# The first two groups of each layer interleaved on the tensor engine, and some block splits moved, in a fused attention and two-layer kernel

**Trace summary.** How to read it: one execution, slowest core, us unless ns; L and a number is a source line. 1 busy time by engine, 2 the same in 40 slices (tenths; PEclk the granted TensorE clock), 3 DMA queues, 4 the chain that set the end, 5 groups by cost and what they waited for, 6 DMA issues and landing times.

```text
span 1131.0 us, 15126 instructions
## 1 busy us (share of the span) xinstructions
PE 1112.3 (98%) x5018; PEld 921.1 (81%) x5018; DVE 877.0 (78%) x1380; ACT 694.8 (61%) x1181; POOL 181.1 (16%) x218
## 2 busy tenths in 40 slices
PE   9999999999999999999999999999999999899998
PEld 8878778887888887888887888888788888688998
DVE  6896987878986678996677897667898666877766
ACT  7855755567765557775566775556776455676222
POOL 4854059500000000000000000000000000000110
PEclk9999999999999999999999999999999999999999
DMA  9859968762237442237452335544233744232652
GB/s 370 272 151 352 316 145 302 219 227 101 87 122 178 143 153 103 86 110 168 149 168 92 97 110 147 163 143 143 78 110 114 163 147 149 75 112 75 158 159 71
DMA packets 142269, 176.10 MB, mean 156 GB/s; under 512 B 92400, under 2 KB 113008, under 8 KB 129392
## 3 DMA queue, kind: packets, MB, share of 16 engines
q0 software_dynamic: 17280, 115.35, 30.6%
q1 hardware_dynamic: 124480, 59.27, 18.8%
q10 hardware_dynamic: 432, 0.52, 0.1%
HBM read 147.98 MB, written 27.13 MB: 155 GB/s over the span
## 4 chain that ended last, share of the span: by engine, by line
PE 90%; DVE 5%; issue 2%; ACT 1%; DMA 1%; SPq 1%; DVEq 0%; ACTq 0%
PE ring L2012 41%; PE out_acc L1989 17%; PE y_acc L1989 16%; PE ring L2163 6%; PE y_acc L2197 2%; PE y_acc L1921 2%; PE ring L2029 2%; PE y_acc L1931 1%; DVE act L1706 1%; PE ring L2179 1%; PE out_acc L2253 1%; DVE h_lo L1506 1%; DMA qk_in<-in_q_dram 1%; PE out_acc L2197 1%; DVE h_lo L1661 0%
## 5 line engine op out<-in xcount | busy, mean ns | idle before, releaser
L2012 PE MATMUL ring<-x_ops,stream 128*128 128x512 f32 x1260 | 308.7, 390 | 0.9 <-DVE w_in L1689 0.9
L2012 PEld LDWEIGHTS ring<-x_ops,stream 128*128 128x128 f32 x1260 | 235.7, 188 | 52.0 <-DVE w_in L1689 3.0
L1108 ACT CAST h_hi<-act 128x512 fp32r<-128x512 f32 x280 | 173.6, 620 | 138.2 <-DVE act L1698 130.7
L2012 PE MATMUL ring<-y_ops,stream 128*128 128x512 f32 x840 | 223.9, 394 | 5.5 <-ACT w_in L1122 2.8
L1661 DVE TENSOR_TENSOR h_lo<-act,h_hi 128x512 fp32r<-128x512 f32 x280 | 196.7, 703 | 13.5 <-ACT h_hi L1108 11.5
L1989 PE MATMUL y_acc<-h_hi,wd 128*128 128x512 f32 x560 | 202.0, 390 | 2.1 <-DVE h_lo L1661 2.1
L868 POOL DMA_DIRECT2D stream<-combined x120 | 64.3, 535 | 852.2 <-PE ring L2012 787.8
L1989 PE MATMUL out_acc<-h_hi,wd 128*128 128x512 f32 x560 | 195.8, 390 | 0.8 <-DVE h_lo L1661 0.4
L2012 PEld LDWEIGHTS ring<-y_ops,stream 128*128 128x128 f32 x840 | 157.2, 189 | 44.9 <-ACT w_in L1122 5.0
L1098 ACT ACTIVATE act<-w_in 128x512 f32<-128x512 f32 x240 | 151.2, 632 | 61.1 <-DVE w_in L1678 53.1
L1989 PEld LDWEIGHTS y_acc<-h_hi,wd 128*128 128x128 f32 x560 | 105.1, 188 | 25.8 <-issue 4.1
(11 more groups left out here) (281 smaller groups left out, 1500.5 us busy)
## 6 DMA issues: line engine op xcount, KB each, us to landing
stream<-combined POOLq DMA_DIRECT2D x100, 1024.0 KB, 5.1
stream<-combined POOLq DMA_DIRECT2D x20, 512.0 KB, 4.2
combined<-wg SPq DMA_DIRECT2D x18, 512.0 KB, 6.3
combined<-y_ops SPq DMA_DIRECT2D x14, 512.0 KB, 6.7
qk_in<-in_k_dram SPq DMA_DIRECT2D x9, 512.0 KB, 8.8
qk_in<-in_q_dram SPq DMA_DIRECT2D x9, 512.0 KB, 10.1
v_in<-in_v_dram SPq DMA_DIRECT2D x72, 64.0 KB, 2.4
combined<-wu SPq DMA_DIRECT2D x8, 512.0 KB, 8.2
```

What stands on the lines that cost most here:

```text
L1108: nc.scalar.copy(h_hi[:, unit_slot(i, k), :], block_at(i, k)).then_inc(unit_hi[k], 1)
L2012: ins = nc.tensor.matmul(part_bank(i, part), streamed(group_base(p) + i, s, w_part, at), made[:, 0 if x_part else 1, OPERAND[part], :], st ...
```

**Old kernel.**

- time, median of 3 runs: 1131.47 us (1131.47 to 1132.72)
- the profiled execution: its own time, its span: 1132.96 us, 1131.0 us
- PE busy: 1112.3 us, 98% of the span
- DVE busy, ACT busy: 877.0 us (78%), 694.8 us (61%)
- PE's share of the chain that ended last: 90%
- PE busy in 80 to 120 us (middle and end of the first tile): 36.28 of 40.00 us, granted clock 0.96
- PE busy in 145 to 165 us (end of the first tile, first groups of pair 1): 18.09 of 20.00 us
- turn of pair 3 with its first two wide groups, 603.3 to 611.9, to 619.8, to 628.9 us: PE busy: 8.51, 7.28, 8.57 us
- the same three stretches: DVE busy: 5.82, 6.99, 8.20 us
- the three wide groups behind them (10.2 us each): DVE busy: 8.93, 8.60, 10.17 us
- turn of pair 5 and the group behind it, 971.0 to 985.4 us: PE busy: 12.97 of 14.40 us, granted clock 0.88

**Computes.**

```python
def _attn_ref(q, k, v, tau):                      # q, k, v: (1, 6016, 256)
    qn = q / (np.linalg.norm(q, axis=1, keepdims=True) + 1e-06)
    kn = k / (np.linalg.norm(k, axis=1, keepdims=True) + 1e-06)
    s = kn.transpose(0, 2, 1) @ qn / tau          # 256 x 256
    a = softmax(s)                                # along the last axis
    return v @ a

def _moe_ref(x, w_gate, w_val, w_out, rms_g):     # 256 -> 1536 -> 256
    xn = x / np.sqrt(np.mean(x * x, axis=-1, keepdims=True) + 1e-06) * rms_g
    g = xn @ w_gate
    return (g / (1 + np.exp(-g)) * (xn @ w_val)) @ w_out

def _moe2_ref(x, w_in, w_out):                    # 256 -> 2048 -> 256
    h = x @ w_in
    return (h - np.tanh(h)) @ w_out

out = _moe2_ref(_moe_ref(_attn_ref(q, k, v, tau), ...), ...)
```

**Patch.** The list below is what the diff holds. On PE, the first two groups of the gated layer of pair 1, and of the wide layer of every pair, go through `two_groups`, in which their products alternate in one order; before, pair 1 did its group 0 alone, and the wide layer had P4 of its first group one place earlier and P5, P6, P3 of the second group among the "down" blocks of the first. ACT's copies of P5 and P6 for the second group move ahead accordingly. In `turn`, PE finishes both sums of y (`down_block` 1 and 0) ahead of x part 1, and DVE makes the low half of block 1 ahead of the product of block 0. In the first tile, weight blocks 5 and 6 (counted from 0) are split one unit earlier (at units 4 and 5 in place of 5 and 6), block 11 right behind the sum of y in place of unit G + 1, the transpose of v is at unit 6 in place of 4 and its split at 8 in place of 7, and DVE makes the low halves of T1, T2 and T3 of the first pair's x behind the tile's last unit.

```diff
@@ -28,11 +28,12 @@
 STAGES = 6
 SLOTS = 3
 EARLY = 4
+BETWEEN = "between"
 RAW_UNITS = 3
 
 FOLDED = 12
 WARM_START, WARM_COLUMNS = 12, 256
-V_TURN_AT, V_SPLIT_AT = 4, 7
+V_TURN_AT, V_SPLIT_AT = 6, 8
 TAKE_AT = 8
 PARTS = 7
 H_RING = 6
@@ -108,7 +109,7 @@
 
 
 
-    LATE = {u: EARLY + 1 + n for n, u in enumerate((5, 6, 8, 9, 10, 11, G + 1, G + 4, G + 5, G + 6, G + 9, G + 12))}
+    LATE = {u: EARLY + 1 + n for n, u in enumerate((4, 5, 8, 9, 10, 11, BETWEEN, G + 4, G + 5, G + 6, G + 9, G + 12))}
     assert EARLY + 1 + len(LATE) == BLOCKS
     WSTAGES = 3
 
@@ -504,19 +505,21 @@
         def use_base(p):
             return (p - 1) * USES
 
+        BOTH_ORDER = ((0, P1), (0, P2), (0, P5), (0, P6), (1, P1), (0, P3), (0, P7), (1, P2), (1, P5), (0, P4),
+                      (1, P6), (1, P3), (1, P7), (1, P4))
         product_at = {}
         for i in range(GROUPS):
-            if i not in (G, G + 1):
-                for n, part in enumerate(PART_ORDER):
-                    product_at[i, part] = i * PARTS + n
-        turned_products = [(G, P1), (G, P2), (G, P5), (G, P6), (G + 1, P1), (G, P3), (G, P7), (G + 1, P2), (G, P4),
-                           (G + 1, P5), (G + 1, P6), (G + 1, P3), (G + 1, P7), (G + 1, P4)]
-        for n, name in enumerate(turned_products):
-            product_at[name] = G * PARTS + n
+            for n, part in enumerate(PART_ORDER):
+                product_at[i, part] = i * PARTS + n
+        for n, (later, part) in enumerate(BOTH_ORDER):
+            product_at[G + later, part] = G * PARTS + n
+        first_at = dict(product_at)
+        for n, (later, part) in enumerate(BOTH_ORDER):
+            first_at[later, part] = n
 
         def products(p, i, part):
 
-            return group_base(p) * PARTS + product_at[i, part] + 1
+            return group_base(p) * PARTS + (first_at if p == 1 else product_at)[i, part] + 1
 
         def unit_count(p, i, k):
 
@@ -1062,6 +1065,7 @@
                         square_x(0, N1)
                 cast_unit(G - 1, ("value", G - 1))
                 sum_y(0, TILE)
+                split_block(LATE[BETWEEN])
                 for d in range(KC):
                     act_e.wait_ge(x_full, 2 * KC + d + 1)
                     copy_x(N2, d, out_acc[:, d, :], TILE)
@@ -1205,8 +1209,12 @@
                     cast_x(LAST, SHORT, 1)
 
             def gated_group(p, i):
-                copy_p1(p, i)
-                copy_p5(p, i)
+                if p > 1 or i != 1:
+                    copy_p1(p, i)
+                    copy_p5(p, i)
+                if p == 1 and i == 0:
+                    copy_u(p, 0)
+                    copy_p1(p, 1)
                 if i > 0:
                     cast_block(p, i - 1, 0)
                 elif p > 1:
@@ -1217,9 +1225,12 @@
                     cast_pair_v(2 * p + 1, TILE if p < PAIRS else SHORT)
                 if i == V_LOW_AT[1] and p < PAIRS:
                     cast_pair_v(2 * p + 2, TILE)
-                copy_u(p, i)
+                if p > 1 or i > 0:
+                    copy_u(p, i)
                 curve_of(p, i, 0, ACT.Silu)
                 curve_of(p, i, 1, ACT.Silu)
+                if p == 1 and i == 0:
+                    copy_p5(p, 1)
                 cast_block(p, i, 1)
 
             def wide_group(p, i):
@@ -1231,9 +1242,11 @@
                     if g > 1:
                         copy_p1(p, i)
                     cast_block(p, i - 1, 2)
-                    copy_p5(p, i)
+                    if g > 1:
+                        copy_p5(p, i)
                     (next_x(p, g) if p < PAIRS else last_x(g))
-                    copy_u(p, i)
+                    if g > 1:
+                        copy_u(p, i)
                 if g == 3:
                     if p < PAIRS:
                         pair_root(p)
@@ -1243,8 +1256,12 @@
                 curve_of(p, i, 0, ACT.Tanh)
                 curve_of(p, i, 1, ACT.Tanh)
                 cast_block(p, i, 0)
+                if g == 0:
+                    copy_p5(p, i + 1)
                 curve_of(p, i, 3, ACT.Tanh)
                 cast_block(p, i, 1)
+                if g == 0:
+                    copy_u(p, i + 1)
                 curve_of(p, i, 2, ACT.Tanh)
                 cast_block(p, i, 3)
                 if g == 0 and p == PAIRS:
@@ -1614,9 +1631,7 @@
                     dve.wait_ge(x_diff, 3)
                     nc.vector.tensor_tensor(x_t4, xt[:, 1, :], x_t2, ALU.subtract).then_inc(x_diff, 1)
                 if f == 14:
-                    low_operand(0, (B21, T1))
-                if f == 15:
-                    low_operand(0, (T2, T3))
+                    low_operand(0, (B21,))
 
             def first_tile():
                 scale_x(0, TILE, 0)
@@ -1653,7 +1669,7 @@
                         split_block(LATE[G + f])
                     first_next(f)
                 low_unit(0, U - 1, TILE)
-                low_operand(0, (B22, T4))
+                low_operand(0, (T1, T2, T3, B22, T4))
 
             def low_block(p, i, k):
                 dve.wait_ge(unit_hi[k], unit_count(p, i, k))
@@ -1734,8 +1750,8 @@
                                         ALU.subtract).then_inc(yop_lo, 1)
 
             def turn(p):
+                low_block(p, G - 1, 1)
                 gate_times_value(p, G - 1, 0)
-                low_block(p, G - 1, 1)
                 low_block(p, G - 1, 0)
                 dve.wait_ge(yop_hi, PARTS * (p - 1) + Y_ORDER.index(B22) + 1)
                 dve.wait_ge(y_copied, 2 * p - 1)
@@ -2038,9 +2054,9 @@
                 pe.wait_ge(c11_ready, n)
                 make_next_x(p, 0)
                 down_block(p, G - 1, 1)
+                down_block(p, G - 1, 0)
                 pe.wait_ge(unit_made[0], n - 1)
                 make_next_x(p, 1)
-                down_block(p, G - 1, 0)
                 if p < PAIRS:
                     pe.wait_ge(c12_ready, n)
                     make_next_x(p, 2)
@@ -2102,23 +2118,19 @@
                     part_6(i)
                     part_3(i)
                     if i == 1:
-                        pe.wait_ge(*(po_turned, outs_base(p) - KC) if p > 1 else (out_turned, KC))
+                        pe.wait_ge(po_turned, outs_base(p) - KC)
                     down_block(p, i - 1, 1)
                     part_7(i)
                     if i == 1:
-                        pe.wait_ge(*(po_turned, outs_base(p)) if p > 1 else (y_ready, KC))
+                        pe.wait_ge(po_turned, outs_base(p))
                     down_block(p, i - 1, 0)
                     part_4(i)
 
                 def behind_wide(i, q, j):
-                    if i != G + 1:
-                        part_1(i)
+                    part_1(i)
                     part_5(i)
-                    if i == G + 1:
-                        pe.wait_ge(yop_lo, PARTS * p)
                     down_half_block(q, j, 0, 0)
-                    if i != G + 1:
-                        part_2(i)
+                    part_2(i)
                     part_6(i)
                     down_half_block(q, j, 0, 1)
                     part_3(i)
@@ -2129,30 +2141,50 @@
                     part_4(i)
                     down_block(q, j, 2)
 
-                arrive(0)
+                def two_groups(i):
+
+                    arrive(i)
+                    part_1(i)
+                    part_2(i)
+                    part_5(i)
+                    part_6(i)
+                    arrive(i + 1)
+                    part_1(i + 1)
+                    part_3(i)
+                    part_7(i)
+                    part_2(i + 1)
+                    part_5(i + 1)
+                    part_4(i)
+                    part_6(i + 1)
+                    part_3(i + 1)
+
                 if p == 1:
-                    for part in (part_1, part_5, part_2, part_6, part_3, part_7, part_4):
-                        part(0)
+                    two_groups(0)
+                    pe.wait_ge(out_turned, KC)
+                    down_block(p, 0, 1)
+                    part_7(1)
+                    pe.wait_ge(y_ready, KC)
+                    down_block(p, 0, 0)
+                    part_4(1)
                 else:
+                    arrive(0)
                     behind_wide(0, p - 1, GROUPS - 1)
-                for i in range(1, G):
+                    arrive(1)
+                    behind_gated(1)
+                for i in range(2, G):
                     arrive(i)
                     behind_gated(i)
                 turn(p)
-                arrive(G)
-                part_1(G)
-                part_2(G)
-                part_5(G)
-                part_6(G)
-                arrive(G + 1)
-                part_1(G + 1)
-                part_3(G)
-                part_7(G)
-                part_2(G + 1)
-                part_4(G)
-                for i in range(G + 1, GROUPS):
-                    if i > G + 1:
-                        arrive(i)
+                two_groups(G)
+                pe.wait_ge(yop_lo, PARTS * p)
```

(8 more changed lines are left out.)

**Effect.** New time over old: 1.004, so close to no change.

The changed kernel takes 1136.41 us (median of 6 runs, 1135.57 to 1136.96) where the kernel before takes 1131.47 us on the same chip: a ratio of 1.004, with a 95% interval of 1.003 to 1.005, so it is slower. The profiled execution took 1136.25 us and has a span of 1134.2 us. That is 3.2 us above the span before; the other 1.7 us of the medians' difference lie between executions, since the profiled one of before (1132.96 us) was itself 1.5 us above its median.

A forecast was written before the change was run, and what follows sets the result against it. PE (98% busy) bounds the kernel, so only idle or slow-clock stretches can be won: 3.4 + 1.4 + 1.6 + 1.2 - 0.6 = 7.0 us, less 0.5 us, giving 1125.0 us from 1131.5; range 1121.0 to 1129.5 us, 8 in 10.

The forecast's parts named there:

- 0.6 us won in the forecast: Five turns: 0.3 us won in each of four full turns, 1.2 us, and 0.6 us lost in pair 5's.
- Removing the wait at 83.78 us in the first tile: First tile: earlier splits of blocks 5, 6 and later transpose of v remove most of PE's 2.27 us wait and slow matmuls: 3.4 us.
- 0.5 us was taken off for new waits: First tile: allowance of 0.5 us for new waits, subtracted from the summed gain of 7.0 us.
- the 1.8 us that the forecast put down to the lower clock: First tile: twelve matmuls behind PE's wait take 4.54 us, against 2.72 us further on; 1.8 us lost at lower granted clock.
- The wait of 1.45 us at 115.74 us: First tile: PE's wait for weight block 11 goes when it is split behind the sum of y: 1.4 us won.
- The start of pair 1: Start of pair 1: two PE waits of 0.85 us each get other work in the new order: 1.6 us won.
- the 5.9 us of the forecast for the whole start: First tile and start of pair 1: gains of 3.4, 1.4 and 1.6 us, less 0.5 us for new waits.
- The full turns: Four full turns: the mixed order's gain less the late y operands' cost leaves 0.3 us won in each, 1.2 us.
- The delay of the y operands: Turns: ACT takes x part 1 before y's second sum; PE makes that part 1.36 us later, delaying y operands as much.
- the win of the mixed order: Turns: PE's waits, such as 0.42 us for the wide layer's first low half, and nearby shortfalls are won: about 2 us.
- The turn of pair 5: Turn of pair 5: it has nothing to cover the late y operands, so 0.6 us is lost.
- The other side: Slower case, 1136.9 us: late operands cost five turns 1.4 us each, blocks 5 and 6 late, first tile wins nothing; chance 0.06.

**Why the prediction was wrong.**

The forecast was 1125.0 us, 6.5 us faster; the kernel is 4.9 us slower. The main cause of the outcome is the new order of the turn, in which PE finishes both sums of y ahead of x part 1, while ACT's program still has the copy of x part 1 ahead of y's second sum. ACT idles until the copy's source is made (2.38 us in the turn of pair 3) and so is late with the operands that PE needs next. With that order alone put into the kernel before, the time rises by 5.0 us, to 1137.13 us; with ACT's one copy moved behind y's second sum in the changed kernel, it falls from 1136.41 to 1130.14 us (4.8 us by the ratios to the kernel before). The second cause is that the whole gain in the first tile was given back at another weight block; with that block split later the kernel took 1131.5 us, 4.9 us less. Of the 11.4 us between forecast and result, the five turns make 5.2 us (0.6 us won in the forecast, 4.6 us lost in the profile), the first tile 4.3 us, and the rest is 0.25 us in the gated groups of pair 1 and 1.7 us that lie between the profiled executions and the medians.

Point by point:

- **Removing the wait at 83.78 us in the first tile, 3.4 us to win: the wait went, the gain did not come.** Blocks 5 and 6 split earlier and v transposed later did what was said: PE has no wait between 54 and 98 us. But PE came to unit 11 earlier, by 5.05 us, and there ACT and DVE have the split of block 10 in their program, whose transfer landed at 100.27 us; SP had issued it only 0.5 us earlier than before, behind other transfers. ACT idled 4.97 us for it, PE waited 4.31 us for a low half that stood behind the split on DVE, and the clock fell (0.86 from 84 to 108 us), so that nine matmuls took 4.21 us where nine take 2.04 us. This is the step that failed at the start: 0.5 us was taken off for new waits, and the first tile won nothing at all (PE is level with the kernel before at 143 us). With block 10 split behind the sum of y the wait was gone, 1.4 us of waiting came up at block 11, and the time was 1131.5 us. With the first tile as before the change and only the order of the turns new, PE happened to come to unit 11 sooner as well, at full clock (1.00, where the kernel before shows 0.64 behind its wait), and waited 1.08 us for block 10 (landed at 100.31 us): the 1.8 us that the forecast put down to the lower clock were not lost in every execution, and the next arrival is close behind PE's own pace in the kernel before too. The Trainium skill, page "DMA: Bandwidth & Descriptors", section "Where 436 GB/s comes from", puts what one core can move to and from HBM at about 358 GB/s. The trace agrees in the mean, with 351 GB/s from 84 to 108 us in the changed kernel and 360 GB/s in the kernel with block 10 split later; in shorter slices of the same stretch it reaches 420 GB/s, so the figure is not a bound in each of them.
- **The wait of 1.45 us at 115.74 us: right.** It is gone with block 11 split behind the sum of y.
- **The start of pair 1, 1.6 us: right.** The waits of the kernel before at 153.37 and 160.91 us are gone, one of 0.98 us appeared at 163.37 us, and PE, level at 143 us, is 1.63 us ahead at group 2 of pair 1. With block 10 out of the way, that group starts 5.6 us sooner than before. That this is close to the 5.9 us of the forecast for the whole start is in part luck: 1.4 us went to new waits, where 0.5 us had been taken off, and the kernel before lost 1.8 us to the slow clock in this profile, which it does not do in every one.
- **The full turns, 0.3 us won each: wrong in sign.** The delay of the y operands was named, and at the 1.7 us that the forecast left for it (2 us less 0.3 us) it was set too high: measured apart, it costs 1.0 us in a full turn (pairs of 180.61 us against 179.64 us). The term that failed is the win of the mixed order (the first two wide groups alternating on PE), about 2 us a turn in the forecast. It is 0.7 us (178.97 us against 179.67 us with both orders old). The mixed order has a wait of its own in every full turn, which makes most of the difference: PE comes to P4 of the second wide group before DVE has made c22, the sum that has to be taken ahead of P4, and waits 0.98 us. Together the two lose 0.3 us.
- **The turn of pair 5, 0.6 us lost: it lost 3.35 us.** The late operands cost 1.2 us there (the first wide product starts 16.35 us behind the start of the last gated group's products in place of 15.12 us). The larger part was not foreseen: PE waits 2.61 us for c22 in every profile with the mixed order, whether the operands are late or not, and the matmuls behind the wait run at the lower clock. From the last gated group's products to the landmark behind the turn it is 52.02 us with the mixed order alone and 49.63 us with neither, both at a clock of 1.00 between the first wide product and the place of that wait. The wait is 1.63 us longer than in a full turn, and in this turn three operations on the last tile's squares, 1.69 us together, stand ahead of c22 on DVE; that they are the reason is read from the timeline, no run moved them.
- **The other side.** The way to a slower time that was given had the right mechanism for the turns, late operands in every one, and it landed 0.5 us from the measured time. That it came so near is luck: it put 1.4 us net on each turn, where 0.3 us came in four of them and 3.35 us in the fifth, and it had blocks 5 and 6 arrive late, while they were in time and block 10 was what PE waited for. Its chance of 0.06 was too low, as no row carried the net win of 0.3 us a turn or showed room at the next block.

The DVE timeline of the changed kernel in the turn of pair 5 shows what c22 (L1705) stands behind; L1341, L1347 and L1351 are the last tile's squares:

```profile
983.84 0.56 DVE L1341 TENSOR_TENSOR vt<-vt 128x384 f32<-128x384 f32 x1
984.43 0.58 DVE L1347 STREAM_TRANSPOSE scales<-vt 128x384 f32<-128x384 f32 x1
985.05 0.55 DVE L1351 TENSOR_REDUCE sums<-scales 128x12 f32<-128x384 f32 x1
...
988.10 0.68 DVE L1705 TENSOR_TENSOR w_in<-w_in,ring 128x512 f32<-128x512 f32 x1
```

The Trainium skill, page "TensorE: Matmul & The Clock Gate", table at its head, calls ACT's queue a strict FIFO. The trace agrees: ACT was idle for 2.38 us ahead of its copy at 608.87 us though y's second sum, the source of the next copy, was complete about 1.4 us sooner.

What stays open: the 1.7 us of the 4.9 us between the medians that the two profiled executions do not show. The granted clock may be it: of 39 further executions of the kernel before, 11 with a mean clock of 1.000 took 1129.8 to 1131.8 us and 17 with 0.997 took 1132.4 to 1134.2 us, and the profiled one (0.997, 1132.96 us) is of the second kind, while all six of the changed kernel have 0.994 or 0.995. The clocks of the executions behind the median of 1131.47 us are not known, so this is not shown. Open, too, is why some kernels with the new first tile spread so widely (1126.3 to 1136.35 us for the old order of the turn) when the changed kernel itself did not; a clock of 0.998 goes with the shortest and 0.994 with the longest, but 10 us are more than the clock gives.

**What to carry to other kernels.**

When one engine's order is changed, walk through the programs of the engines that consume its results in order: an unchanged copy in a strict queue turned a reorder of twelve matmuls into a loss of 5 us, and moving that one copy undid it. A wait that is removed ahead of a dense stretch of transfers is worth only what the next arrival allows, so look for the next block that is awaited and for when it lands. An interleaving that is good for four equal stages has to be read again for the fifth, which has other work in it, and the new order has to be read for waits of its own in the four as well.

**What the runs showed of the hardware.**

Waits of the same length were followed by different granted clocks. Behind the wait of 2.47 us in the turn of pair 5, the same instructions took 17.86 us at 0.90 in the changed kernel and 16.68 us at 0.99 in the kernel with block 10 split later; behind the wait of 1.40 us they took 15.50 us at 0.89 in the kernel before and 14.08 us at 1.00 in the kernel with both orders old and the first tile new. So up to 1.4 us of a difference between two single traces of this stretch can be the clock alone. The first tile of the kernel before shows the same: behind a wait of 2.27 us twelve matmuls took 4.38 us at a granted clock of 0.64, and behind a wait of 1.92 us at the same place, with only the turns changed, 2.86 us at 1.00. Behind the wait of 2.61 us, three matmuls took 1.65 us in all four profiles in which the first two wide groups alternate on PE, where three take 0.84 us at full clock.

A buffer that was free sooner did not bring its transfer forward, as SP had others to issue first: in the changed kernel the buffer of weight block 10 was free at 86.67 us, 5 us sooner than before, and its transfers were issued from 91.27 us on, 0.5 us sooner.
